# Value products of a clustered attention: both heads side by side, query tiles in threes by head, three buffers

## What was changed

A third buffer is given to `pt`, and slots are ordered by three query tiles of one head, then the same three of the other head. Value products take both heads at once, head 0 in partitions 0 to 63 and head 1 in 64 to 127, for one half of the queries; `o_odd` and the head sum go, and one ScalarE copy evicts each half. The two products of a half stand directly behind one another. The loop over the middle six pairs is written out three pairs at a time. Loads of `v_s` and the copies for the next pair (`stack`) move in the DMA queue's order.

```diff
-                pt = sb(a1, "pt", [P, 2, NT, HS], F32)
+                pt = sb(a1, "pt", [P, SLOTS, NT, HS], F32)
-        DEN = [s // HT % 2 * NT + s % HT * 2 + s // NT for s in range(12)]
+        DEN = [s // NT * NT + s % HT * 2 + s // HT % 2 for s in range(12)]
+        def free_slot(p, s):
+            return 4 * p + (-3, -1, -1, 1)[s // HT]
+        def slot_of(cyc, group):
+            return (cyc + group) % SLOTS
 # sync
                     sp.wait_ge(s_pv, 4 * p)
+                    load_v(p, 0)
                     load_v(p, 1)
-                sp.wait_ge(s_score, 12 * p + 6)
-                stack(p + 1, 0)
                 if 0 < p <= DT + 1:
                     turn_x(p - 1)
-                sp.wait_ge(s_pv, 4 * p + 2)
-                load_v(p + 1, 0)
+                sp.wait_ge(s_score, 12 * p + 9)
+                stack(p + 1, 0)
                 oh_in(p + 1, 0)
 # tensor
-            def weighted_v(p, j, half, first_of_all=False):
...
-                for t in range(0, NT, 2):
-                    pe.matmul(ps[0:D, 6, 0:HS], v_s[:, j, t, :], pt[:, half, t, :], start=(t == 0), stop=(t == NT - 2))
-                    mm = pe.matmul(ps[D:P, 6, 0:HS], v_s[:, j, t + 1, :], pt[:, half, t + 1, :],
-                                   start=(t == 0), stop=(t == NT - 2))
+            def weighted_v(p, cyc, half, keys, first_of_all=False):
+                if keys == 0:
+                    for j in range(2):
+                        pe.wait_ge(s_v[j], 16 * p + 16)
                     if not first_of_all:
-                        pe.wait_ge(s_x, 2 * p)
...
+                        pe.wait_ge(s_x, 2 * p + half)
+                pe.wait_ge(s_pt[keys], 12 * p + NT * half + NT)
+                for t in range(HT * keys, HT * keys + HT):
+                    for j in range(2):
+                        mm = pe.matmul(ps[j * D:(j + 1) * D, 6, 0:HS], v_s[:, j, t, :],
+                                       pt[:, slot_of(cyc, 2 * half + j), t, :], start=(t == 0), stop=(t == NT - 1))
                 mm.then_inc(s_pv, 1)
 # next_score
-                j, t = (n12 // NT) % 2, n12 % NT
+                s = n12 % 12
+                j, t = s // HT % 2, s // NT * HT + s % HT
 # pair, tensor
                 if not first:
-                    weighted_v(p - 1, 1, 1)
+                    weighted_v(p - 1, cyc - 1, 1, 0)
+                    weighted_v(p - 1, cyc - 1, 1, 1)
...
                 transposed(p, 1, 3)
-                weighted_v(p, 0, 0, first_of_all=first)
...
                 transposed(p, 1, 6)
+                weighted_v(p, cyc, 0, 0, first_of_all=first)
+                weighted_v(p, cyc, 0, 1)
                 next_score(p, 9)
                 transposed(p, 0, 7)
                 transposed(p, 1, 7)
-                weighted_v(p, 0, 1)
...
                 next_score(p, 10)
                 transposed(p, 0, 8)
+                next_score(p, 11)
+                transposed(p, 0, 9)
+                o_transpose(p, 0)
                 transposed(p, 1, 9)
-                next_score(p, 11)
...
-                weighted_v(p, 1, 0)
...
                 transposed(p, 0, 10)
-                o_transpose(p, 0)
 # scalar
-            def o_odd_out(n):
-                act.wait_ge(s_pv, n + 1)
-                copy(o_odd[0:D, :], ps[D:P, 6, 0:HS]).then_inc(s_o_odd, 1)
+            def o_out(p, half):
+                act.wait_ge(s_pv, 4 * p + 2 * half + 2)
+                copy(o_t[:, half, :], ps[:, 6, 0:HS]).then_inc(s_ot, 1)
 # vector
-            def head_sum(p, j, half):
-                dve.wait_ge(s_o_odd, 4 * p + 2 * j + half + 1)
-                dve.tensor_tensor(o_t[j * D:(j + 1) * D, half, :], ps[0:D, 6, 0:HS], o_odd[0:D, :],
-                                  ALU.add).then_inc(s_ot, 1)
 # the loop of tensor, scalar and vector
-            with pe.Fori(1, NP - 1) as p:
-                pair(p)
+            with pe.Fori(0, (NP - 2) // SLOTS) as r:
+                for cyc in range(1, SLOTS + 1):
+                    pair(r * SLOTS + cyc, cyc)
```

More of the change, by code:

```diff
@@ L33 @@
 EARLY = 4
+SLOTS = 3
 CH = DT * HS
@@ L70, in clustered_mixer @@
             pair_s = sb(a0, "pair_s", [P, 2, 2, S], F32R)
-            o_odd = sb(a0, "o_odd", [P, HS], F32)
             o_t = sb(a0, "o_t", [P, 2, HS], F32)
+            oh_rows = sb(a0, "oh_rows", [P, S], F32R)
         act_u = sb(ctx, "act_u", [P, NC_ * CH], F32)
@@ L86, in clustered_mixer @@
                 prob = sb(a1, "prob", [P, 2, S], F32)
-                pt = sb(a1, "pt", [P, 2, NT, HS], F32)
+                pt = sb(a1, "pt", [P, SLOTS, NT, HS], F32)
                 onehot = sb(a1, "onehot", [P, HT, 2, 2, 2, 2 * C], BF16)
-                oh_rows = sb(a1, "oh_rows", [P, S], F32R)
                 oh_scale = sb(a1, "oh_scale", [P, 1], F32)
@@ L176, in clustered_mixer @@
         s_pv = sem("s_pv")
-        s_o_odd = sem("s_o_odd")
         s_ot = sem("s_ot")
@@ L363, in _ @@
             sp.wait_ge(s_pv, 4 * NP - 4)
+            load_v(NP - 1, 0)
             load_v(NP - 1, 1)
@@ L632, in transposed @@
                 mm.then_inc(s_pt_pe[u], 1)
-            def weighted_v(p, j, half, first_of_all=False):
[L636 to L640, removed]
-                    if not first_of_all:
-                        pe.wait_ge(s_x, 2 * p)
[L643 to L646, removed]
-                for t in range(0, NT, 2):
-                    pe.matmul(ps[0:D, 6, 0:HS], v_s[:, j, t, :], pt[:, half, t, :], start=(t == 0), stop=(t == NT - 2))
-                    mm = pe.matmul(ps[D:P, 6, 0:HS], v_s[:, j, t + 1, :], pt[:, half, t + 1, :],
-                                   start=(t == 0), stop=(t == NT - 2))
+            def weighted_v(p, cyc, half, keys, first_of_all=False):
+                if keys == 0:
+                    for j in range(2):
+                        pe.wait_ge(s_v[j], 16 * p + 16)
+                    if not first_of_all:
+                        pe.wait_ge(s_x, 2 * p + half)
[4 more added lines that the diff above has]
+                                       pt[:, slot_of(cyc, 2 * half + j), t, :], start=(t == 0), stop=(t == NT - 1))
                 mm.then_inc(s_pv, 1)
             def o_transpose(p, half):
-                pe.wait_ge(s_ot, 4 * p + 2 + half + 1)
+                pe.wait_ge(s_ot, 2 * p + half + 1)
                 for i in range(HT):
@@ L677, in next_score, with pair @@
                 score(g, n12 % 2, j, t)
-            def pair(p, first=False, last=False):
+            def pair(p, cyc, first=False, last=False):
                 next_score(p, 2)
@@ L720, in pair @@
                 transposed(p, 0, 8)
+                next_score(p, 11)
+                transposed(p, 0, 9)
+                o_transpose(p, 0)
                 transposed(p, 1, 9)
-                next_score(p, 11)
-                if last:
-                    transposed(p, 0, 9)
-                weighted_v(p, 1, 0)
-                if not last:
-                    transposed(p, 0, 9)
                 if not last:
@@ L806, in token_out @@
                     mm.then_inc(s_u_pe, 1)
-            pair(0, first=True)
-            with pe.Fori(1, NP - 1) as p:
-                pair(p)
-            pair(NP - 1, last=True)
+            pair(0, 0, first=True)
+            with pe.Fori(0, (NP - 2) // SLOTS) as r:
+                for cyc in range(1, SLOTS + 1):
+                    pair(r * SLOTS + cyc, cyc)
+            pair(NP - 1, NP - 1, last=True)
             token_in(0, 2)
-            weighted_v(NP - 1, 1, 1)
+            weighted_v(NP - 1, NP - 1, 1, 0)
+            weighted_v(NP - 1, NP - 1, 1, 1)
             for t in range(3, NT):
@@ L968, in exp, with evict @@
                                accum_out=den[:, DEN[s % 12]:DEN[s % 12] + 1]).then_inc(s_exp, 1)
-            def evict(p, s, first=False):
-                half, t = s // HT % 2, s % HT
+            def evict(p, cyc, s, first=False):
+                t = s % HT
                 act.wait_ge(s_pt_pe[0], 12 * p + s + 1)
-                if t == 0 and not (first and s < NT):
-                    act.wait_ge(s_pv, 4 * p + s // HT - 1)
-                copy(pt[:, half, 0:HT, t * P:(t + 1) * P],
+                if t == 0 and not (first and s < SLOTS * HT):
+                    act.wait_ge(s_pv, free_slot(p, s))
+                copy(pt[:, slot_of(cyc, s // HT), 0:HT, t * P:(t + 1) * P],
                      ps[:, 4, 0:HS].rearrange("p (k q) -> p k q", k=HT)).then_inc(s_pt[0], 1)
-            def o_odd_out(n):
-                act.wait_ge(s_pv, n + 1)
-                copy(o_odd[0:D, :], ps[D:P, 6, 0:HS]).then_inc(s_o_odd, 1)
+            def o_out(p, half):
+                act.wait_ge(s_pv, 4 * p + 2 * half + 2)
+                copy(o_t[:, half, :], ps[:, 6, 0:HS]).then_inc(s_ot, 1)
             def rows_of_next(p, first=False):
@@ L992, in x_hi, with pair @@
                      ).then_inc(s_xs_hi, 1)
-            def pair(p, first=False, last=False):
-                n = 4 * p
```

(90 more changed lines are left out.)

## The computation

```python
B, H, S, D = 2, 8, 768, 64
q_assign = argmax(q_n @ c_n.T)      # 16 clusters
k_assign = argmax(k_n @ c_n.T)
mask   = q_assign[:, :, :, None] == k_assign[:, :, None, :]
scores = where(mask, (q @ k.T) / sqrt(D), -1e9)
attn   = exp(scores - max(scores)); attn = attn / (sum(attn) + 1e-9)
out    = attn @ v                    # then the MLPs, float32 throughout
```

## Where the time went without the edit

| what | us |
|---|---|
| median of 3 runs (lowest, highest) | 645.66 (644.96, 645.87) |
| profiled execution's own time | 644.24 |
| its span | 642.5 |
| TensorE busy | 636.0 (99%) |
| VectorE busy | 348.6 (54%) |
| ScalarE busy | 285.4 (44%) |
| attention stage, 57 to 95 us: PE, DVE, ACT busy of 38.00 | 38.00, 30.74, 28.08 |
| granted TensorE clock in that stage | 1.00 |
| one row maximum, one exp, one eviction on VectorE, one on ScalarE | 0.95, 0.90, 0.54, 0.49 |
| value product of one pair, and the same one of the next, start at | 156.81, 184.78 |

### One profiled run, no edit

The page is one execution under the profiler, slowest core; times in us unless marked ns, Lnnn a source line. Parts: engine busy times, 40 slices in busy tenths (PEclk is TensorE's granted clock), DMA queues, the critical chain, the costliest instruction groups (busy, mean ns, idle before and its releaser), DMA issues.

```text
span 642.5 us, 10502 instructions
## 1 busy us (share of the span) xinstructions
PE 636.0 (99%) x3866; PEld 565.0 (88%) x3866; DVE 348.6 (54%) x562; ACT 285.4 (44%) x511; POOL 214.2 (33%) x131
## 2 busy tenths in 40 slices
PE   8999999999999999999999999999999999999998
PEld 7767767776776777999999999999989999999997
DVE  6778787787878765632033033123398556651142
ACT  6777777777767763143012013013657145510010
POOL 5574535153448384553030032000464400060000
PEclk8999999999999999999999999999999999999999
DMA  6498665857555422431020010100540220000022
GB/s 224 94 220 191 166 136 132 200 110 190 113 150 116 118 33 67 123 99 66 0 34 17 1 33 17 49 0 1 164 131 1 46 69 1 2 0 1 12 88 98
DMA packets 43343, 53.20 MB, mean 83 GB/s; under 512 B 28368, under 2 KB 32464, under 8 KB 43312
## 3 DMA queue, kind: packets, MB, share of 16 engines
q1 hardware_dynamic: 43312, 52.77, 32.9%
HBM read 24.15 MB, written 3.15 MB: 42 GB/s over the span
## 4 chain that ended last, share of the span: by engine, by line
PE 92%; DVE 4%; ACT 2%; issue 1%; DMA 1%; POOL 0%; POOLq 0%; DVEq 0%
PE ps L573 19%; PE ps L575 19%; PE ps L574 19%; PE ps L630 10%; PE ps L648 10%; PE ps L618 6%; PE ps L619 5%; DVE turn L1441 1%; PE ps L656 1%; PE ps L594 1%; DMA stage<-tok_r_dram 1%; PE ps L609 1%; DVE neg_max L1263 0%; ACT tok_r_s L931 0%; PE ps L745 0%
## 5 line engine op out<-in xcount | busy, mean ns | idle before, releaser
L966 ACT ACTIVATE prob<-ps,neg_max 128x768 f32<-128x768 f32 x96 | 86.4, 900 | 35.0 <-DVE neg_max L1263 34.9
L1263 DVE TENSOR_REDUCE neg_max<-ps 128x1 f32<-128x768 f32 x96 | 90.5, 950 | 13.0 <-PE ps L619 12.3
L1085 ACT ACTIVATE g_s<-ps 128x384 fp32r<-128x384 f32 x48 | 23.6, 492 | 139.4 <-PE ps L575 139.4
L575 PE MATMUL ps<-u_s,ch_s 128*128 128x384 f32 (+1 forms) x256 | 85.5, 334 | 0.0
L573 PE MATMUL ps<-u_s,ch_s 128*128 128x384 f32 (+1 forms) x256 | 85.5, 334 | 0.0
L574 PE MATMUL ps<-u_s,ch_s 128*128 128x384 f32 (+1 forms) x256 | 85.5, 334 | 0.0
L630 PE MATMUL ps<-ident,prob 128*128 128x128 f32 x576 | 84.0, 275 | 0.2 <-DVE pt L1273 0.2
L630 PEld LDWEIGHTS ps<-ident,prob 128*128 128x128 f32 x576 | 67.9, 141 | 15.8 <-ACT prob L966 6.0
L618 PE MATMUL ps<-ka,qa 128*128 128x384 f32 x192 | 73.7, 384 | 0.3 <-ACT prob L966 0.2
L649 PE MATMUL ps<-pt,v_s 128*64 128x384 f32 x192 | 68.8, 494 | 0.0
L648 PE MATMUL ps<-pt,v_s 128*64 128x384 f32 x192 | 68.7, 494 | 0.0
(11 more groups left out here) (164 smaller groups left out, 1335.3 us busy)
## 6 DMA issues: line engine op xcount, KB each, us to landing
stage<-ch_dram SPq DMA_DIRECT2D x9, 768.0 KB, 5.1
qa<-pair_s SPq DMA_DIRECT2D x30, 192.0 KB, 3.0
ka<-pair_s SPq DMA_DIRECT2D x30, 192.0 KB, 4.0
raw<-q_dram SPq DMA_DIRECT2D x8, 384.0 KB, 3.3
raw<-k_dram SPq DMA_DIRECT2D x8, 384.0 KB, 4.7
v_s<-v_dram SPq DMA_DIRECT2D x16, 192.0 KB, 2.4
out_dram<-act_u SPq DMA_DIRECT2D x16, 192.0 KB, 1.9
qb<-pair_s SPq DMA_DIRECT2D x15, 192.0 KB, 3.4
```

The lines of the kernel that those rows point to most:

```text
L575: return pe.matmul(o, a_hi, b_hi, start=False, stop=stop)
L966: act.activation(prob[:, s % 2, :].rearrange("p (c k) -> p c k", c=2), ps[:, 2 * (s % 2):2 * (s % 2) + 2, 0:HS], ACT.Exp, bias=neg_max[:, ...
L1263: dve.tensor_reduce(neg_max[:, s % 12:s % 12 + 1], ps[:, slot:slot + 2, 0:HS], AX.XY, ALU.max, negate=True).then_inc(s_max, 1)
```

## Forecast, written ahead of the run

TensorE was taken as the limit of the attention stage. Per pair, -0.6 + 2.0 + 0.8 - 0.5 gave about +1.6 us, times seven pairs +11 us, so 657 us; predicted 656.5 us, range 648 to 664.

## Timing with the edit

New time over old: 1.0472, so slower.

The changed kernel takes 676.04 us (median of four runs, 674.47 to 676.60) against 645.31 us before on the same chip: the ratio is 1.0472, with a 95% interval of 1.0452 to 1.0492. That is 30.7 us slower, far above the forecast 656.5 us and outside its range.

The account below looks back on a forecast made before the run.

Parts of the forecast that it names:

- Saved shape changes: Value products on TensorE: four become two double ones, so two changes of shape go, saving about 0.6 us per pair.
- Late cluster rows: Rows for the next pair's first score, score 12, land late by DMA; TensorE waits 2 us per pair.
- The landing: Counted from score 9, the next pair's rows are written at 4.0 us and landed by DMA at 6.9 us.
- The other side of the difference: TensorE reaches score 12 at 4.8 us from score 9, after three slots of 1.36 us plus one-hot and output transposes.
- the forecast's sum: Per pair of heads: -0.6 + 2.0 + 0.8 - 0.5, about +1.6 us; over seven pairs +11 us.
- The six slots 3 to 8: Scores with no value product between: VectorE owes about 10 us against TensorE's 9.7; 0.8 to 1.2 us lost per pair.
- the whole 0.5 us of stalls of the kernel before: Today's TensorE stalls, 0.5 us per pair, said to partly recover the loss at scores 3 to 8.
- Seven pairs and no edges: The loss of about 1.6 us per pair was multiplied by seven pairs with a successor, giving +11 us.

## Looking back

### Why the prediction missed

The forecast was 656.5 us with a range of 648 to 664; measured were 676.04 us, against 645.31 before. Slower was right, the size was less than half of it, and the main cause was another than the one named.

**The main cause.** A pair of heads has twelve slots, one for each head and 128 queries. The change puts two value products of 2.1 us into one piece of 4.0 us, twice per pair, and leaves six score slots between the pieces without one. A slot's chain (score on TensorE, row maximum 0.95 us on VectorE, exp 0.90 us on ScalarE) has PSUM banks for only two slots. From the start of score 7 to the end of its exp it took 2.9 us (158.30 to 161.18), where two slots give TensorE 2.8 us of work, so without a value product between them nothing is left over for what else VectorE has to do. During the long piece both slots under way are soon done and VectorE then idles for 3.0 us; between the pieces TensorE waits for maxima and evictions that stand late in VectorE's order. A pair went from 27.97 to 31.57 us. With only the first half's product taken apart again, score 9 ahead of it and the output behind its second part, the kernel took 658.11 us: 17.9 of the 30.7 us came back, 2.2 us per pair. That is the largest single part, and it was shown on the chip. How much of it is the length of the product, its place ahead of score 9 or the moved output was not tried.

**Saved shape changes, forecast 0.6 us per pair.** This held by the trace. A double product takes 4.02 us to the work behind it where two took 2.08 each, and the 0.17 us on entry is paid once: 0.3 us for each of two pieces.

**Late cluster rows, forecast 2 us per pair and the largest term.** The next pair's first score (score 12) needs cluster rows that ScalarE writes behind exp 9 and a DMA brings. This is the step that failed. The landing was right: score 12 starts 6.8 us after score 9, forecast 6.9. The other side of the difference was wrong. The forecast had TensorE at score 12 after 4.8 us; it came there after about 6.1, because it had already lost 1.0 us at slot 8 and 0.3 us in smaller gaps. So the row wait was 0.7 us per pair, and the kernel without the rows of head 0 took 671.28 us, 4.8 us less, where the forecast's sum would have asked for 14.

**The wait at slot 8 stood nowhere in the sum.** The transposes of slot 8 need the bank that slot 7's eviction empties. Before, a value product stood between the transposes of slots 7 and 8, and score 9's maximum and the eviction were done under it. Now the product stands ahead of score 9, only 0.35 us of one-hot transposes lie between, and VectorE takes the maximum and the denominators first: 1.0 us lost. So the stretch from score 9 to score 12 did lose the 2.0 us that the forecast gave it, but by luck: two thirds of it came from waits that it did not name, and rows on time would have brought back 0.7. Behind score 12, where the sum had nothing, 0.6 us more were lost, 0.5 of it at slot 11: its transposes waited for the eviction of slot 10, which ran from 174.52 to 175.07 behind a maximum and an output.

**The six slots 3 to 8, forecast 0.8 us per pair.** The place was right and the term too small: 1.9 us were lost (1.5 at score 6, 0.4 at scores 7 and 8). The forecast compared VectorE's sum of work with TensorE's, 10 against 9.7 us, and added little for order. The maximum of score 4 stands in VectorE's program behind an eviction and an output. Its score was complete at about 153.0 us, and it started at 154.67. With that maximum moved forward alone the kernel took 669.86 us, 6.2 us less, 0.6 us per pair by the trace; what was left was again an eviction late in VectorE's order, that of slot 3.

**The sum.** Its own terms give 1.7 us per pair and not 1.6, with the uncovered slots at the low end of their range and the whole 0.5 us of stalls of the kernel before taken off, though the text says partly. Measured in one pair: 2.0 us from score 9 to score 12, 1.9 at the six slots, 0.6 behind score 12, less 0.6 for the shape changes and 0.4 for the stalls of before, which is the 3.5 us that the pair grew by. So the size was missed at the six slots (1.1 us) and behind score 12 (0.6 us).

**Seven pairs and no edges.** The sum counted seven pairs with a successor. In fact score 6 waits in all eight, and the first pair waits another 2.5 us, since head 1's operands are wanted at score 3 and not at score 6. The second pair's cluster matmuls started 7.6 us later than before (54.59 against 46.99 us), of which a middle pair's loss explains 3.6. A part of the rest is the granted clock, 0.68 against 0.83 in the stretch from 10 to 20 us and 0.83 against 1.00 (the upper of its two levels, 2.4 GHz) from 20 to 30 us: behind the 2.5 us of idling, score matmuls took 0.52 us instead of 0.34. With all four parts apart the clock from 20 to 30 us was 1.00 in spite of a like wait of 2.65 us, so the idling alone does not set it. From 30 us on it was 1.00, so it explains nothing of the middle pairs.

**What stays.** With all parts in the old places and the row DMAs left out the pair was still 28.6 us against 27.97, and the kernel 657.29 us. The heads side by side, the third buffer and the loop of three pairs stood in every run, so their share was not measured apart; together with the order in threes it can be no more than about 0.6 us of a middle pair there. With the row DMAs in, that order ran into new waits of 0.95 us at score 3 and 0.7 us at score 12 and took 664.97 us, slower than with the first half alone apart. So the change has a cost in the DMA queue, too. How it divides between the sooner need for head 1 and the moved turning of the output (2.66 us of issue) was not separated.

The Trainium skill, page "PSUM — Partial Sum Buffer", section "Engine vs sequencer instructions", says that the queues of ScalarE and VectorE are strictly first in, first out, and that matmuls start in program order. This trace agrees for VectorE: it stood idle for 0.25 and 0.24 us ahead of an eviction and an output, while the maximum of score 4, whose score was complete at about 153.0 us, waited behind them until 154.67. And the eviction of slot 7 started at 167.60 us, behind a maximum started at 166.42, though its bank was full at about 167.04, and TensorE waited 0.9 us for it.

### What to carry to other kernels

Work that depends on no fresh result is the cover for a latency chain, and its worth lies in where it stands, not only in what it costs: before joining two such pieces, count how many slots of the chain stay uncovered on each side and what each other engine still has to do while the long piece runs. An order of work on the other engines that was laid out around such a piece has to be laid out anew when the piece moves. When one wait is priced, first settle how late the waiting engine itself will be; waits ahead of it swallow it. Where a wait has several causes, check the one that the profile names against what the instruction needs. And when the order of tiles changes, read off which operand is now wanted soonest, in the first round as well.

### What the runs showed of the hardware

The DMAs of the cluster rows (48 KB each) took 2.1 us from issue to landing in the least case; the median was 2.4 us before the change and 2.8 us after it. The Trainium skill, page "DMA: Bandwidth & Descriptors", section "Anatomy of one DMA — SWDGE (gpsimd) path", gives about 2.0 us of fixed time for a DMA on another path, that of GpSimd. The least case here, on the queue of SyncE, lies close to it.

Unexpected was how much of a queue's time goes into issuing. The six copies of one head took 4.4 and 5.0 us of issue (160.83 to 165.24 in the changed kernel, 171.72 to 176.73 for the other head). One turning of the output took 1.47 us of issue there, with the queue free before it, and 2.66 us where it stood directly behind copies. In that kernel the small row transfers behind it were issued 1.1 us after their data was written.
